# Attention, expert layer and rational layer on one core: the product with v gives x transposed, the gate by pairs of heads, k's eviction on ScalarE

**Profiler page.** The page is one execution under the profiler, slowest core; times in us unless marked ns, Lnnn a source line. Parts: engine busy times, 40 slices in busy tenths (PEclk is TensorE's granted clock), DMA queues, the critical chain, the costliest instruction groups (busy, mean ns, idle before and its releaser), DMA issues.

```text
span 1156.1 us, 21546 instructions
## 1 busy us (share of the span) xinstructions
PE 1085.6 (94%) x6070; PEld 883.8 (76%) x6072; DVE 832.8 (72%) x1112; ACT 616.4 (53%) x1402; POOL 385.1 (33%) x393
## 2 busy tenths in 40 slices
PE   6999999259999999999988999999999999999997
PEld 4888887138888888888766777887787788788786
DVE  3888886964524122122239999999999999999997
ACT  3888886223433222222235666666666666666664
POOL 2343000461213121121258953333333333333332
PEclk9999999569999999999998999999999999999999
DMA  8888763327151111110241001001000100100100
GB/s 171 193 206 192 169 163 94 146 82 250 41 189 36 45 45 36 45 40 34 101 147 28 10 1 54 18 0 51 22 0 35 38 0 0 54 0 0 37 1 37
DMA packets 121709, 81.25 MB, mean 70 GB/s; under 512 B 99470, under 2 KB 100206, under 8 KB 121680
## 3 DMA queue, kind: packets, MB, share of 16 engines
q1 hardware_dynamic: 116416, 64.64, 20.0%
q0 software_dynamic: 5264, 16.26, 4.5%
HBM read 62.78 MB, written 19.40 MB: 71 GB/s over the span
## 4 chain that ended last, share of the span: by engine, by line
PE 46%; DVE 34%; issue 15%; DMA 2%; SPq 1%; ACT 1%; DVEq 0%; ACTq 0%; POOL 0%; POOLq 0%
DVE den L1213 8%; DVE gT_lo L1219 8%; DVE den L1211 5%; DVE num L1197 5%; PE ps L1465 4%; PE ps L1467 4%; PE ps L1466 4%; PE ps L1444 4%; PE ps L1446 4%; PE ps L1445 4%; PE ps L1331 3%; PE ps L1311 3%; PE ps L1321 2%; PE ps L1454 2%; PE ps L1351 2%
## 5 line engine op out<-in xcount | busy, mean ns | idle before, releaser
L698 POOL TENSOR_SCALAR den<-den,coef 128x512 f32<-128x512 f32 x96 | 80.8, 842 | 271.8 <-ACT den L852 271.8
L1552 PE MATMUL ps<-wout_hi,gT_hi 128*128 128x512 f32 x384 | 153.4, 399 | 11.8 <-DVE gT_lo L1219 8.4
L1554 PE MATMUL ps<-wout_hi,gT_lo 128*128 128x512 f32 x384 | 151.3, 394 | 0.0
L1553 PE MATMUL ps<-wout_lo,gT_hi 128*128 128x512 f32 x384 | 150.5, 392 | 0.0
L701 POOL TENSOR_TENSOR den<-den,lin 128x512 f32<-128x512 f32 x96 | 129.3, 1347 | 36.3 <-ACT lin L854 34.7
L1215 DVE SCALAR_TENSOR_TENSOR num<-num,coef,den 128x512 f32<-128x512 f32 x96 | 137.7, 1434 | 3.4
L1538 PE MATMUL ps<-x2T_hi,win_hi 128*128 (+1 forms) x336 | 133.0, 396 | 0.8 <-DVE num L1203 0.8
L1540 PE MATMUL ps<-x2T_hi,win_lo 128*128 (+1 forms) x336 | 133.0, 396 | 0.0
L1539 PE MATMUL ps<-x2T_lo,win_hi 128*128 (+1 forms) x336 | 132.8, 395 | 0.0
L852 ACT ACTIVATE den<-ps 128x512 f32<-128x512 f32 x96 | 57.6, 600 | 123.8 <-PE ps L1540 122.7
L1097 DVE TENSOR_TENSOR xT_lo<-ps,xT_hi 128x512 fp32r<-128x512 f32 x27 | 18.7, 691 | 121.4 <-ACT xT_hi L790 121.4
(11 more groups left out here) (199 smaller groups left out, 2485.4 us busy)
## 6 DMA issues: line engine op xcount, KB each, us to landing
w_raw<-moe_w SPq DMA_DIRECT2D x32, 512.0 KB, 6.0
k_in<-k SPq DMA_DIRECT2D x32, 240.0 KB
v_in<-v SPq DMA_DIRECT2D x32, 240.0 KB
q_in<-q SPq DMA_DIRECT2D x32, 192.0 KB
x_rows<-x_sb SPq DMA_DIRECT2D x32, 192.0 KB, 3.3
out<-out_sb SPq DMA_DIRECT2D x24, 256.0 KB, 2.1
x_raw<-y_rows SPq DMA_DIRECT2D x22, 256.0 KB, 2.6
wout_raw<-moe_w_out SPq DMA_DIRECT2D x4, 1024.0 KB, 7.7
```

The lines of the kernel that those rows point to most:

```text
L1552: mm(bank, gT_hi[:, gs, tok], wout_hi[:, f, :], start=f == 0, stop=False, skip_group_check=True)
L1553: mm(bank, gT_hi[:, gs, tok], wout_lo[:, f, :], start=False, stop=False, skip_group_check=True)
L1554: last = mm(bank, gT_lo[:, gs, tok], wout_hi[:, f, :], start=False, stop=f == FD - 1, skip_group_check=True)
```

**Starting point.**

| what | value |
|---|---|
| time, median of 3 | 1159.77 us |
| the profiled execution's own time, and its span | 1157.95 us, 1156.1 us |
| the attention stage | from about 23 us to about 202 us of the span |
| busy in 100 to 140 us: PE, DVE, ACT | 39.42, 33.99, 33.17 of 40.00 us |
| granted TensorE clock in that stretch | 1.00 |
| DMA share in 60 to 100 us and in 140 to 180 us | 0.86, 0.68 |
| ScalarE copying 128x512 out of PSUM (L852, L803) | 600, 599 ns each |
| TensorE, all transposes of k of a block (L1299) | 0.60 us |

**Reference program.**

```python
# attention: 4 sequences x 768 positions x 8 heads x 64; chunks of 32 queries see
# 8 memory keys and the keys from 16 before to 8 after the chunk
scores = scale * q_c @ k_full.T
a = exp(scores - max); a = a / (a.sum(-1) + 1e-9)
x[chunk] = a @ v_full                       # -> x: 3072 tokens x 512
# expert layer (8 experts, top 1)
logits = x @ w_gate + modality_bias[modality_id]     # w_gate: 512 x 8
e = argmax(logits); gate_w = softmax(logits)[e]
y[token] = gate_w * (relu(x @ w1[e]) @ w2[e])
# rational layer
h = y @ w_in;  g = P(h) / (Q(h) + 1e-6);  out = g @ w_out
```

**Patch.** The product with v has v as the stationary operand and gives x transposed and not yet divided, the even heads on the lower and the odd heads on the upper 64 output partitions. ScalarE copies that to SBUF (xT). TensorE transposes it back to rows, which VectorE divides by the sums into x_sb. The logits come from xT by pairs of heads, against a w_gate padded with zeros so that each head has columns of its own; VectorE multiplies them by the reciprocals of the sums and adds them over the heads, so the transposes of the logits at the end of the stage go. The transposes of x and the gate products of block n-2 stand directly after the scores in TensorE's queue, ahead of the transposes of the probabilities. k's copy out of PSUM goes from VectorE to ScalarE. In the diff, small hunks (semaphores, a helper, a wait of the loads) are left out.

```diff
@@ -160,8 +160,8 @@
     rden = sba("rden", [QB, 2, HEADS])
     pT = sba("pT", [KEYS, 2, HEADS, QB])
     x_sb = sba("x_sb", [QB, 2, D])
-    xTg = sba("xTg", [P, DC, QB])
-    logitsT = sba("logitsT", [E, N])
+    xT = sba("xT", [P, HH, QB])
+    lg_heads = sba("lg_heads", [QB, HEADS, E])
     warm_up = sba("warm_up", [P, 512], BF16)
@@ -192,7 +192,7 @@
     before_pb = sbb("before_pb", [QB, QB], BF16)
     before_blockb = sbb("before_blockb", [P, 2, NB * E + E], BF16)
     onesb = sbb("onesb", [QB, 1], BF16)
-    wg = sbb("wg", [P, DC, E])
+    wg = sbb("wg", [P, DC, 2, E])
     mid = sbb("mid", [QB, NB, 2], I32)
     mbias = sbb("mbias", [QB, 2, E])
     midf = sbb("midf", [QB, 2, NB])
...
...
@@ -469,7 +466,10 @@
         traffic(0, 1)
         sp.dma_start(mask[:, 1:BPS, :], masks[:, 1:BPS, :]).then_inc(mask_in[1], 16)
         sp.dma_start(cst[:, :], consts).then_inc(consts_in, 16)
-        sp.dma_start(wg[:, :, :], w_gate.rearrange("(c p) e -> p c e", p=P)).then_inc(wg_in, 16)
+        sp.wait_ge(wg_zero, 1)
+        for half in range(2):
+            rows = slice(half * DH, (half + 1) * DH)
+            sp.dma_start(wg[rows, :, half, :], w_gate.rearrange("(c p) e -> p c e", p=P)[rows, :, :]).then_inc(wg_in, 16)
         sp.dma_start(mid[:, :, :], modality_id.rearrange("(i p) w -> p i w", p=QB)).then_inc(small_in, 16)
         sp.dma_start(mbias[:, :, :], modality_bias.rearrange("(o m) e -> o m e", o=1).to_broadcast([QB, 2, E])).then_inc(small_in, 16)
         sp.dma_start(coef[:, 0:4], a.rearrange("(o m) -> o m", o=1).to_broadcast([P, 4])).then_inc(small_in, 16)
...
@@ -724,9 +724,10 @@
             nc.scalar.activation(qT[:, s, :, :], ps[:, PQ, 0:HH * QB], ACT.Copy, scale=float(DH) ** -0.5).then_inc(qT_out, 1)
-        def gate_evac(n):
-            act.wait_ge(gate_done, n + 1)
-            nc.scalar.activation(logitsT[:, bass.ds(n * QB, QB)], ps[0:E, PQ, HH * QB:(HH + 1) * QB], ACT.Copy).then_inc(gate_out, 1)
+        def kT_evac(n, s):
+            if from_block(n, 2):
+                act.wait_ge(s_done, 2 * n - 2)
+            nc.scalar.activation(kT[:, s, :, :], ps[:, PK, 0:HH * KEYS], ACT.Copy).then_inc(kT_out, 1)
         def exps(n, s, half):
             act.wait_ge(max_done, 2 * n + half + 1)
@@ -745,25 +746,25 @@
                 act.wait_ge(pv_done, n - 1)
             nc.scalar.activation(pT[:, s, HH:HEADS, :], ps[:, PPT0 + 1, 0:HH * QB], ACT.Copy).then_inc(pT_out[1], 1)
-        def xTg_evac(n):
-            act.wait_ge(xTg_done, n + 1)
+        def xT_evac(n):
+            act.wait_ge(pv_done, n + 1)
             if from_block(n, 1):
+                act.wait_ge(rows_done, n)
                 act.wait_ge(gate_done, n)
-            nc.scalar.activation(xTg[:, :, :], ps[:, PX, 0:DC * QB], ACT.Copy).then_inc(xTg_out, 1)
+            nc.scalar.activation(xT[:, :, :], ps[:, PPV, 0:HH * QB], ACT.Copy).then_inc(xT_evac_done, 1)
         def step(r, c):
             (now, s, _), (after, s_after, _), (ahead, s_ahead, _) = (block_at(r, c, d) for d in range(3))
-            rows, routed = block_at(r, c, -2)[0], block_at(r, c, -3)[0]
+            rows = block_at(r, c, -2)[0]
+            if is_block(rows):
+                xT_evac(rows)
             if is_block(now):
                 pT_evac1(now, s)
             if is_block(after):
                 exps(after, s_after, 0)
             if is_block(ahead):
                 qT_evac(ahead, s_ahead)
-            if is_block(routed):
-                gate_evac(routed)
-            if is_block(rows):
-                xTg_evac(rows)
+                kT_evac(ahead, s_ahead)
             if is_block(after):
                 exps(after, s_after, 1)
@@ -914,12 +915,7 @@
         V = nc.vector
         V.memset(warm_up[:, :], 0.0).then_inc(warm_up_set, 1)
-
-        def kT_evac(n, s):
-            dve.wait_ge(qkT_done, n + 1)
-            if from_block(n, 2):
-                dve.wait_ge(s_done, 2 * n - 2)
-            V.tensor_copy(kT[:, s, :, :], ps[:, PK, 0:HH * KEYS]).then_inc(kT_out, 1)
+        V.memset(wg[:, :, :, :], 0.0).then_inc(wg_zero, 1)
         def maxima(n, s, half):
             dve.wait_ge(s_done, 2 * n + half + 1)
@@ -950,27 +946,34 @@
         def normalise(n, s, used):
             dve.wait_ge(den_step, 2 * n + 2)
-            dve.wait_ge(pv_done, n + 1)
+            dve.wait_ge(rows_done, n + 1)
             if from_block(n, 2):
                 dve.wait_ge(x_stored[s], 16 * used)
-                dve.wait_ge(xTg_done, n - 1)
             V.tensor_tensor(x_sb[:, s, :].rearrange("p (h d) -> p h d", h=HEADS),
-                            ps[0:QB, PPV, :].rearrange("p (h d) -> p h d", h=HEADS),
+                            ps[0:QB, PX, :].rearrange("p (h d) -> p h d", h=HEADS),
                             rden[:, s, :].rearrange("p (h o) -> p h o", o=1).to_broadcast([QB, HEADS, DH]), ALU.mult).then_inc(x_done, 1)
+        def logits(n, s):
+            dve.wait_ge(gate_done, n + 1)
+            dve.wait_ge(den_step, 2 * n + 2)
+            V.tensor_tensor(lg_heads[:, :, :], ps[0:QB, PPT0, HH * QB:HH * QB + HEADS * E].rearrange("p (h e) -> p h e", e=E),
+                            rden[:, s, :].rearrange("p (h o) -> p h o", o=1).to_broadcast([QB, HEADS, E]), ALU.mult).then_inc(gate_out, 1)
+            dve.wait_ge(gate_out, n + 1)
+            V.tensor_reduce(lg[:, bass.ds(n, 1), :].rearrange("p o e -> p (o e)"), lg_heads[:, :, :].rearrange("p h e -> p e h"),
+                            AX.X, ALU.add).then_inc(logits_done, 1)
+
         def step(r, c):
-            (now, s, _), (after, s_after, _), (ahead, s_ahead, _) = (block_at(r, c, d) for d in range(3))
+            (now, s, _), (after, s_after, _) = (block_at(r, c, d) for d in range(2))
             rows, s_rows, used = block_at(r, c, -2)
-            if is_block(rows):
-                normalise(rows, s_rows, used)
             if is_block(after):
                 maxima(after, s_after, 0)
             if is_block(now):
                 pT_evac0(now, s)
             if is_block(after):
                 maxima(after, s_after, 1)
-            if is_block(ahead):
-                kT_evac(ahead, s_ahead)
+            if is_block(rows):
+                logits(rows, s_rows)
+                normalise(rows, s_rows, used)
             if is_block(now):
                 denominators(now, s)
@@ -998,8 +1001,8 @@
         V.tensor_tensor(bias2[:, 0, :, :], over_e(midf[:, 0, :]), over_i(mbias[:, 0, :]), ALU.mult)
         link(V.tensor_tensor(bias2[:, 1, :, :], over_e(midf[:, 1, :]), over_i(mbias[:, 1, :]), ALU.mult))
         link(V.tensor_tensor(bias2[:, 0, :, :], bias2[:, 0, :, :], bias2[:, 1, :, :], ALU.add))
-        dve.wait_ge(logits_done, 1)
-        link(V.tensor_tensor(lg[:, :, :], logits_of(ps), bias2[:, 0, :, :], ALU.add))
+        dve.wait_ge(logits_done, NB)
+        link(V.tensor_tensor(lg[:, :, :], lg[:, :, :], bias2[:, 0, :, :], ALU.add))
         link(V.tensor_reduce(lmax[:, :], lg[:, :, :], AX.X, ALU.max))
         V.tensor_tensor(ldiff[:, :, :], lg[:, :, :], over_e(lmax[:, :]), ALU.subtract).then_inc(ldiff_done, 1)
@@ -1326,65 +1329,55 @@
                 pe.wait_ge(pT_out[half], n + 1)
             pe.wait_ge(v_inn[s], 32 * used + 32)
             if from_block(n, 1):
+                pe.wait_ge(xT_evac_done, n)
+            for i in range(HH):
+                for half in range(2):
+                    last = mm(ps[half * DH:(half + 1) * DH, PPV, i * QB:(i + 1) * QB], v_in[:, s, 2 * i + half, :],
+                              pT[:, s, half * HH + i, :], start=True, stop=True)
+            last.then_inc(pv_done, 1)
+
+        def x_transposes(n):
+            pe.wait_ge(xT_evac_done, n + 1)
+            if from_block(n, 1):
                 pe.wait_ge(x_done, n)
-            for h in range(HEADS):
-                last = mm(ps[0:QB, PPV, h * DH:(h + 1) * DH], pT[:, s, (h % 2) * HH + h // 2, :], v_in[:, s, h, :], start=True, stop=True)
-            last.then_inc(pv_done, 1)
-
-        def x_transposes(n, s):
-            pe.wait_ge(x_done, n + 1)
-            if from_block(n, 1):
-                pe.wait_ge(xTg_out, n)
             for c in range(DC):
-                last = T(ps[:, PX, c * QB:(c + 1) * QB], x_sb[:, s, c * P:(c + 1) * P], ident[0:QB, 0:QB])
-            last.then_inc(xTg_done, 1)
+                last = T(ps[0:QB, PX, c * P:(c + 1) * P], xT[:, c, :], ident[:, :])
+            last.then_inc(rows_done, 1)
         def gate_products(n):
-            pe.wait_ge(xTg_out, n + 1)
             if not from_block(n, 1):
-                pe.wait_ge(wg_in, 16)
-
-            pe.wait_ge(qT_out, min(n + 5, NB) if isinstance(n, int) else n + 5)
+                pe.wait_ge(wg_in, 32)
+
+            pe.wait_ge(pT_out[0], min(n + 2, NB) if isinstance(n, int) else n + 2)
             if from_block(n, 1):
                 pe.wait_ge(gate_out, n)
             for c in range(DC):
```

(30 more changed lines are left out.)

**After the run.** Run time went up by 4.0%.

The changed kernel takes 1206.08 us (median of 4 runs, 1205.86 to 1206.90) against 1159.79 us before: a ratio of 1.0403, 95% interval 1.0386 to 1.0421. It is 46 us slower. The profiled execution has a span of 1204.3 us, 48.2 us more than the 1156.1 us of before.

The account below looks back on a forecast made before the run. The prediction took TensorE to set the attention pace before, and a closed loop between ScalarE and TensorE after. 1160 us, +44 for 29 longer steps and -3 at the stage's end, gave 1201 us, range 1182 to 1219.

Parts of the forecast that it names:

- k's copy on ScalarE: Attention stage: ScalarE gains k's copy out of PSUM, about 0.60 us in its own part of each step.
- The loop: Attention stage: ScalarE copies xT, TensorE does x, gate, probabilities, ScalarE copies those, then next exponentials; step 7.05 us.
- ScalarE's own work: Each attention step: exponentials 1.56, copies of pT 0.49, qT 0.47, xT 0.46, k 0.60, less overlap: 4.85 us.
- Work saved on TensorE: Attention stage: cheaper gate products, perhaps 0.5 us, and v product two heads at a time; TensorE's step sum could be 4.7 us.
- The 29 steps: Attention steps in which the loop is closed, each 1.5 us longer: +44 us.
- TensorE's work in the loop: ScalarE's wait in each step: x about 0.5, gate about 0.5, probabilities 0.99 us, before hand-overs.
- hand-overs: Passing between TensorE and ScalarE in each attention step, 0.2 us of the 2.2 us wait.
- The end of the stage: End of attention: loses the logit transposes and a step of delay, some -3 us.
- behind the stage: Routing and what follows: routing waits for the whole attention stage, so nothing later hides the loss; no change counted.
- The clock: Attention stage: a fall of the granted clock in TensorE's new pauses would lengthen the 2 us in the loop.
- The way to the other side: Attention: xT's copy comes early, ScalarE alone sets 4.9 us steps, about 1142 us; chance of faster by over 0.3%: 0.07.

**Why the prediction was right.**

**The main cause.** The change makes TensorE and ScalarE take turns. ScalarE copies the transposed x (xT) only after its exponentials; TensorE transposes it back behind that copy, then does the gate products and the transposes of the probabilities, all in program order; and ScalarE's next instruction needs those last transposes. A step of the attention stage grew from 5.53 to 6.875 us, and 29 steps are 40.4 of the 48.2 us between the two profiled spans. The proof is in the order alone: with the transposes of x and the gate products put behind the transposes of q and k in TensorE's queue, and no work removed, the kernel took 1178.4 instead of 1206.1 us. Of what remains over the kernel before, 20.9 us between the profiled spans, 15.1 us lie in the 29 steps; undisturbed these take 5.8 or 5.9 us, and the next scores wait there for k's copy on ScalarE.

**The loop, piece by piece.** The forecast was a step of 7.05 us: 4.85 us of ScalarE's own work and 2.2 us in which it waits for TensorE. Measured were 6.875 us with a wait of 2.12 or 2.05 us, so 4.8 us of its own. (The 6.875 is the mean of 6.91 and 6.84 us, which alternate.) What is taken out of the loop shortens the step by its full length, and what is added outside it costs nothing. Without the gate products (0.61 us) in the loop, the step took 6.26 or 6.19 us and the kernel 1186.6 us. Without k's copy on ScalarE, and with the clock held up, it took 6.36 or 6.43 us. With the product with v done twice, 0.66 us more for TensorE in each step, the step kept its 6.91 and 6.84 us.

**Work saved on TensorE.** The product with v lies outside the loop, and its saving was forecast as worth nothing; that is what happened. It fell from 1.50 to 0.88 us. The gate products fell from 0.83 to 0.77 us (in the chain from 0.76 to 0.61, where 0.5 was forecast), but the new order puts them into the loop, where they cost their 0.61 us; TensorE's busy time fell from 39.42 to 27.92 of 40 us, and the difference became waits for ScalarE. The Trainium skill, page "TensorEngine Tiling (Array Packing)", section "Performance Considerations", names this very swap of stationary and moving operand with column tiling; the rows agree that it speeds TensorE up, and this case shows what it is worth where another engine's queue closes a loop.

**k's copy on ScalarE** was counted as 0.60 us in the loop and not as the cause. Put alone into the kernel before, it lengthened the step from 5.53 to 5.88 us, because the next scores then wait for it, and the kernel took 11 us more (1172.4 against 1161.3). That is a quarter of the loss, and it does not simply add to the rest: in the closed loop moving the copy back gives 0.48 us a step, and with the loop opened by the order of TensorE's queue the copy is what the scores wait for, 0.84 to 0.87 us, in steps of 5.82 us.

**The terms that were mis-sized.** The 29 steps were forecast as +44 us and were +40.4. TensorE's work in the loop came out almost as forecast, 1.97 us for 1.99, but by luck: the transposes of the probabilities take 0.72 us in the chain and not 0.99, those of x 0.64 and the gate products 0.61 and not 0.5 each. What made the step 0.18 us shorter than forecast is the rest: hand-overs of 0.12 us and not 0.2, and 4.8 us of ScalarE's own and not 4.85. The end of the stage was forecast as -3 us, for the transposes of the logits that go and a step of delay; it was +5.8, and this is the largest error. The transposes did go (1.41 + 0.47 us in the chain of before), but TensorE ran the last blocks at the lower clock level: three groups that take 0.64, 0.61 and 0.72 us in the last step at full clock take 1.09, 1.15 and 1.36 us in the next. Over that stretch (three times x, three times the gate, once the probabilities, twice v) it is 11.1 us in place of 6.2. With the product with v done twice the same stretch, scores of block 31 to the bias, took 21.5 instead of 23.7 us although it holds more work, at a granted clock of 0.87 and 0.84 in place of 0.63 and 0.50 (230 to 240 and 240 to 250 us). Also, VectorE's preparation of the bias, which used to be done while it waited, came into the chain with 2.4 us by the trace; in the run with it moved away the time was the same within the interval, so its worth is not shown. The 2.5 us behind the stage were forecast as 0, and no kernel can be charged with them: in the fourteen traces of this case that part takes 953.1 to 956.4 us, and in the kernel before with k's copy alone moved it takes 956.0.

The span grew by 48.2 us where 41 were forecast. Forecast less measured, the errors are +3.6 us for the steps, -8.8 for the end of the stage, -2.5 for what is behind it and +0.5 for its start. Steps forecast too long thus hid a part of an end forecast with the wrong sign. The medians grew by 46.3 us only, since the profiled execution of the kernel before was 1.8 us faster than its median; so the forecast of 1201 us misses 1206 by 5 us and not by 7.

**The clock.** It was named as what would lengthen the loop. In the changed kernel it did so in one of the 29 steps (8.10 us instead of 6.9) and at the end. With k's copy back on VectorE it decided the outcome: the loop was shorter by 0.48 us, but seven of the 29 steps took about 8 us, 1203.6 us in all; with the product with v doubled besides, no such step and 1189.7 us. So more work for TensorE kept the clock up there. The doubled product alone points the same way, more weakly: 1201.6 against 1206.1 us, but one of its four executions took 1206.7 us, with a slow step of 9.23 us. How busy TensorE is does not decide it by itself. With the transposes of x and the gate products late, it was busy for 19.98 of 25 us at full clock, and the clock fell in four steps; with the gate products alone late, it was busy for 115.09 of 155 us, and the clock never fell in them. What does decide it stays open.

**The way to the other side** was that xT's copy comes early and ScalarE alone sets a step of 4.9 us, 1142 us. With that copy alone moved ahead of the second half of the exponentials, the step took 6.27 or 6.35 us, five steps took over 8 us at the lower clock, and the kernel 1197.8 us. It took more than that: the queues of both engines reordered (1171.2 us), one small operation of VectorE in another form (1160.0 us), and loads, product with v and preparation moved (1153.6 us, steps of 5.09 and 5.29 us, ratio 0.9941, interval 0.9927 to 0.9955). So a kernel with the new forms of the product and the gate can be faster than before, by 7 us. How much of that belongs to the new forms, and how much to the loads, the reduction and the preparation, which were not tried in the kernel before, stays open.

**What to carry to other kernels.**

When a change inserts a hand-over between two engines (one copies, the other uses it, the first needs the result next), write down both queues in program order and follow the chain until it returns to its start: if it does, everything in it adds up, and work saved outside it is worth nothing. Look for the slack on the way: a copy can be issued one stage earlier, a consumer one stage later. The granted clock can take back what a shorter loop gives: here 0.48 us less in each step was worth 2.5 us in all, and 12 us once TensorE had more work. So look at the clock of the stretch, and at the undisturbed steps, before the loop is called wrong.

**What the runs showed of the hardware that was not expected.**

**A small VectorE operation can last as long as GpSimd's.** The addition of a constant to 96x8 elements took 0.17 us with GpSimd idle and 1.02 to 1.13 us in eleven blocks where it met GpSimd's 1.13 us subtraction; as a reduction it took 0.15 to 0.17 us throughout. The Trainium skill says so, page "SBUF — State Buffer", section "Who interferes with whom": a two-port form of VectorE such as the addition of a constant shares a port pair with GpSimd and one blocks the other, and a reduction never contends; it adds that tensor_tensor with both inputs in SBUF contends with GpSimd's reads. The traces agree with all three, as far as the instructions shown here go. The third is in the kernel before, in the routing (timeline: start us, us, engine, line, instruction):

```profile
209.85 4.50 POOL L620 TENSOR_TENSOR w_lo<-w_raw,w_hi 128x2048 fp32r<-128x2048 f32 x1 [99.56 <-ACT w_hi L784]
...
210.13 4.24 DVE L1036 TENSOR_TENSOR tend<-toff,ntile 96x8 f32<-96x8 f32 x1
...
239.93 9.21 DVE L1120 TENSOR_SCALAR e_of<-e_of,e_last 1x32 f32<-1x32 f32 x1
240.00 9.09 POOL L620 TENSOR_TENSOR w_lo<-w_raw,w_hi 128x2048 fp32r<-128x2048 f32 x2
```

An addition of 96x8 elements lasts 4.24 us and a minimum with a constant for each row, on 1x32 elements, 9.21 us, each ending within 0.05 us of GpSimd's. The second starts 0.07 us before GpSimd's two instructions by the record and still ends after both; why it does not go first is not shown. Both stand in the chain that ended last in that stretch; what their removal would be worth was not tried.

The kernel with all queues reordered took 11 us less with the reduction (1160.0 against 1171.2 us). The eleven blocks can explain up to 9.6 us of it (an estimate: eleven times 1.04 less 0.17 us); differences of the granted clock between executions are in it too. In the changed kernel the addition lasts 0.53 to 0.78 us beside GpSimd, outside the loop.

**Products on the two column halves start in pairs.** The product with v is recorded as sixteen instructions, two for each of its eight products, with 64 stationary columns. In turn on the two halves of the output partitions they start two at a time, 7 ns apart, every 82 ns; half after half, one starts every 82 ns, but for 0.24 us in the middle, in which the halves overlap. In the kernel before, with 96 stationary and 64 moving columns, one starts every 85 ns. So the pace of the starts doubles. The whole product takes 0.88 us in turn and 1.26 us half after half, a factor of 1.43, since one instruction lasts 0.25 us by the record, and the last one counts in full. The Trainium skill, page "TensorEngine Tiling (Array Packing)", section "Overview", gives up to 2 for a dimension of 64 or less; the pace of the starts agrees, and a product as short as this one stays below it.

**ScalarE's instructions follow each other faster than they last.** In the changed kernel q's copy starts at 105.95 us and lasts 0.47 us, and k's starts 0.37 us after it; k's lasts 0.58 us and the next instruction starts 0.48 us after it. Between instructions of ScalarE the pitch is what counts in a loop. At the hand-over to TensorE the duration counts: xT's copy starts at 108.34 us, lasts 0.48 us, and the transposes behind it start at 108.87 us.
